# Attention and two MLPs in one kernel: the second Mish matmul by seven block products, its weights streamed from DRAM

## The diff under test

From the third group on (7 of 9), the product of the 256 x 2048 block of g by the 2048 x 512 weights is split into 2 x 2 blocks and made by seven block products (Winograd's form of Strassen's method) in place of eight. A block product is 8 chunks of K by 3 terms, each a matmul of 256 columns: 168 matmuls in place of 96 of 512 columns. The four sums of the blocks of g are made by VectorE for each Mish part, and the high and low halves then cover 7 blocks of 128 columns and not 4 (896 and not 512 elements a partition). Three accumulators in two banks take the products; ScalarE and VectorE add intermediate results between them.

The output weights no longer stay in SBUF. Group 0 uses them as they are split; they are also stored to a scratch in DRAM. GpSimd makes four sums of weight blocks for each of 8 chunks, once, and these are split and stored too. Group 1 (plain, 96 matmuls of 512 columns) loads its weights from the scratch. Each of the other seven groups loads 28 pieces of 256 KB through 8 buffers. GpSimd no longer splits four of the weight pieces; ScalarE and VectorE do. `PLAN` has a new order, and fewer warm-up transposes.

```diff
+PLAIN = 2
+A11, A22, A12, S1, S2, S4, S3 = 1, 2, 3, 4, 5, 6, 0
+T3, T2, T4, T1, B11, B12, B21, B22 = range(8)
+B_BLOCKS = 8
+HALF = DM // 2
+N_CH = F2C // 2
+IN_X, IN_Y, IN_Z = 0, 1, 2
+def in_pairs(a, b, to):
+    return [((a, b, c, to), (a, b, c + 1, to)) for c in range(0, N_CH, 2)]
+def x_and_z(c):
+    return [((A11, B11, c, IN_X), (S1, T1, c, IN_Z))]
+FIRST_Y = in_pairs(S2, T2, IN_Y)
+FIRST_XZ = [x for c in range(N_CH) for x in x_and_z(c)]
+OTHERS = in_pairs(S3, T3, IN_Y) + in_pairs(A12, B21, IN_X) + in_pairs(A22, T4, IN_Y) + in_pairs(S4, B22, IN_Z)
+N_PR = len(FIRST_Y + FIRST_XZ + OTHERS)
+def products(r):
+    if r < GROUPS - 1:
+        return FIRST_Y + FIRST_XZ + OTHERS
+    return [x for i in range(N_CH // 2) for x in FIRST_Y[i:i + 1] + FIRST_XZ[2 * i:2 * i + 2]] + OTHERS
+def first_xz(r):
+    return len(FIRST_Y) if r < GROUPS - 1 else 1
+FIRST, Y_NEXT, X_LAST, Y_LAST, Z_LAST = 12, 16, 20, 24, 28
+WO_ROOMS = 8
+QUARTERS = ((1, 0), (0, 1), (0, 0), (1, 1))
...
-WARM = (33, 17, 2, 13, 9, 2, 3, 10, 5, 12, 3, 26, 3)
-WARM_EARLY = 8
+WARM = (33, 17, 6, 10, 6, 4, 3, 15, 23)
+WARM_EARLY = 7
...
-        MI_BANK = (BA, BB)
-        MO_BANK = (BA, BC)
+        MI_BANK = (BB, BD)
+        MO_PLACE = tuple(banks[:, bank, HALF * i:HALF * (i + 1)] for bank, i in ((BC, 0), (BA, 0), (BC, 1)))
...
+            def load_wo(r, s):
+                n = N_PR * (r - PLAIN) + s
+                if n >= WO_ROOMS:
+                    sp.wait_ge(mo_done, N_FIRST * PLAIN + n - WO_ROOMS + 1)
+                else:
+                    for i in range(4):
+                        sp.wait_ge(w2_stored[i], 64)
+                    sp.wait_ge(t_stored, 16 * N_CH)
+                    sp.wait_ge(mo_done, N_FIRST * PLAIN)
+                room, ((_, b, c, _), (_, b2, c2, _)) = n % WO_ROOMS, products(r)[s]
+                if c == c2:
+                    first = min(b, b2)
+                    of = wd[c, :, first:first + 2]
+                else:
+                    of = wd[c:c + 2, :, b].rearrange("u r p n -> r u p n")
+                sp.dma_start(wo[:, room], of).then_inc(wo_in[room], 16)
...
-            def w2_split(piece):
-                room, came = room_of(piece)
-                raw, n = raw_of(piece), SPLIT_BY_POOL.index(piece) + 1
-                pool.wait_ge(w_in[room], 16 * came)
-                pool.tensor_scalar(raw, raw, S_W, 0.0, ALU.mult, ALU.add).then_inc(w2_scaled, 1)
-                pool.wait_ge(w2_scaled, n)
-                pool.tensor_scalar(WH[:, piece], raw, 1.0, 0.0, ALU.mult, ALU.add).then_inc(w2_hi, 1)
-                pool.wait_ge(w2_hi, n)
-                pool.tensor_tensor(WL[:, piece], raw, WH[:, piece], ALU.subtract).then_inc(w2_lo, 1)
+            def t_sums(c):
+                b11, b12, b21, b22 = (t_raw[:, i] for i in range(4))
+                t2, t4, t1 = (t_own[:, i] for i in range(3))
+                pool.wait_ge(t_in, 16 * (c + 1))
+                if c == 0:
+                    wait_split(pool, ROOMS[OWN][-1])
+                else:
+                    pool.wait_ge(t_lo, 2 * c)
+                pool.tensor_tensor(t1, b12, b11, ALU.subtract).then_inc(t_sum, 1)
+                pool.tensor_tensor(b12, b22, b12, ALU.subtract).then_inc(t_sum, 1)
+                pool.wait_ge(t_sum, 4 * c + 1)
+                pool.tensor_tensor(t2, b22, t1, ALU.subtract).then_inc(t_sum, 1)
+                pool.wait_ge(t_sum, 4 * c + 3)
+                pool.tensor_tensor(t4, b21, t2, ALU.subtract).then_inc(t_sum, 1)
...
-            def mish_out(r, i, part):
...
-                for m in (2 * part, 2 * part + 1):
-                    for term, (a, b) in enumerate(TERMS):
-                        mm = pe.matmul(banks[:, MO_BANK[i]], (gT_hi, gT_lo)[a][:, m, P * i:P * (i + 1)], w2o(b, m),
-                                       start=(m == 0 and term == 0), stop=(m == F2C - 1 and term == 2))
-                if part == 7:
-                    mm.then_inc(mo_done, 1)
...
+            def mish_out(r, s):
+                n = N_PR * (r - PLAIN) + s
+                (a, b, c, to), (a2, b2, c2, to2) = products(r)[s]
+                if s == 0 and r < GROUPS - 1:
+                    pe.wait_ge(a_done, TPG * (r + 1) + 1)
+                elif s == 0:
+                    pe.wait_ge(c_done, 3 * (r - PLAIN) - 1)
+                elif s == first_xz(r) and r < GROUPS - 1:
+                    pe.wait_ge(a_done, TPG * (r + 1) + 2)
+                elif s == first_xz(r):
+                    pe.wait_ge(c_done, 3 * (r - PLAIN))
+                elif s == FIRST:
+                    pe.wait_ge(v_done, r - PLAIN + 1)
+                elif s == Y_NEXT:
+                    pe.wait_ge(x_kept, r - PLAIN + 1)
+                elif s == X_LAST:
+                    pe.wait_ge(u_done, r - PLAIN + 1)
+                elif s == Y_LAST:
+                    pe.wait_ge(c11_done, r - PLAIN + 1)
+                if s < FIRST and to == to2:
+                    pe.wait_ge(g_lo, N_MI * r + c2 + 1)
+                room = n % WO_ROOMS
+                pe.wait_ge(wo_in[room], 16 * (n // WO_ROOMS + 1))
+                for i, (blk, chunk, place_of, unit) in enumerate(((a, c, to, int(c == c2 and b > b2)), (a2, c2, to2, int(c != c2 or b2 > b)))):
+                    for term, (x, y) in enumerate(TERMS):
+                        mm = pe.matmul(MO_PLACE[place_of], (gT_hi, gT_lo)[x][:, chunk, blk], wo[:, room, unit, y],
+                                       start=(s in (0, first_xz(r)) and i == 0 and term == 0),
+                                       stop=((s < FIRST and c2 == N_CH - 1 and (i == 1 or c == c2) or s + 1 in (Y_NEXT, X_LAST, Y_LAST, Z_LAST) and i == 1)
+                                             and term == 2),
+                                       skip_group_check=True)
+                mm.then_inc(mo_done, 1)
...
+            def g_sums(r, n):
+                at = N_MI * (r + 1) + n
+                g = gbuf[:, n % 2].rearrange("r (b n) -> r b n", n=P)
+                dve.wait_ge(mish_done, at + 1)
+                at -= N_MI * PLAIN
+                dve.tensor_tensor(g[:, S1:8:3], g[:, 0:2], g[:, A22:A12 + 1], ALU.add).then_inc(g_summed, 1)
+                dve.wait_ge(g_summed, at + 1)
+                dve.tensor_tensor(g[:, S3], g[:, A11], g[:, 0], ALU.subtract).then_inc(g_sum_done, 1)
+                dve.tensor_tensor(g[:, S2:S4 + 1], g[:, S1:8:3], g[:, A11:S1 + 1:3], ALU.subtract).then_inc(g_sum_done, 1)
             def g_low(r, n):
                 dve.wait_ge(g_hi, N_MI * (r + 1) + n + 1)
-                if r < 0 and n in (0, 4):
-                    wait_split(dve, ROOMS[2 + n // 4][-1])
-                dve.scalar_tensor_tensor(out=gT_lo[:, 2 * n:2 * n + 2].rearrange("r c n -> r (c n)"), in0=gbuf[:, n % 2],
-                                         scalar=S_G, in1=gT_hi[:, 2 * n:2 * n + 2].rearrange("r c n -> r (c n)"),
-                                         op0=ALU.mult, op1=ALU.subtract).then_inc(g_lo, 1)
+                if r < 0:
+                    for room in gt_rooms(1, n):
+                        wait_split(dve, ROOMS[room][-1])
+                blocks = 4 if r < PLAIN - 1 else 7
+                dve.scalar_tensor_tensor(out=gT_lo[:, n, 0:blocks].rearrange("r b n -> r (b n)"), in0=gbuf[:, n % 2, 0:blocks * P],
+                                         scalar=S_G, in1=gT_hi[:, n, 0:blocks].rearrange("r b n -> r (b n)"), op0=ALU.mult,
+                                         op1=ALU.subtract).then_inc(g_lo, 1)
...
+            def plus(to, place_of, other):
+                return dve.scalar_tensor_tensor(out=to, in0=MO_PLACE[place_of], scalar=1.0 / OUT_SCALE, in1=other, op0=ALU.mult,
+                                                op1=ALU.add)
+            def add_v(r):
+                dve.wait_ge(x_kept, r - PLAIN + 1)
+                plus(v_sum, IN_Y, kept).then_inc(v_done, 1)
+            def add_u(r):
+                dve.wait_ge(mo_done, mo_before(r) + Y_NEXT)
+                plus(u_sum, IN_Y, kept).then_inc(u_done, 1)
+            def quarter(r, i):
+                wait(dve, stored[i % 2], 16 * (2 * r + i // 2))
+                if i == 1:
+                    dve.wait_ge(u_done, r - PLAIN + 1)
+                    dve.wait_ge(mo_done, mo_before(r) + X_LAST)
+                    plus(osb[:, 1], IN_Z, u_sum).then_inc(c_done, 1)
+                elif i == 2:
+                    dve.wait_ge(mo_done, mo_before(r) + Y_LAST)
+                    plus(osb[:, 0], IN_Y, kept).then_inc(c_done, 1)
+                else:
+                    dve.wait_ge(mo_done, mo_before(r) + Z_LAST)
+                    plus(osb[:, 1], IN_Z, v_sum).then_inc(c_done, 1)
...
+            def keep_x(r):
+                act.wait_ge(mo_done, mo_before(r) + FIRST)
+                wait(act, c_done, 3 * (r - PLAIN))
+                act.activation(kept, MO_PLACE[IN_X], ACT.Copy, scale=1.0 / OUT_SCALE).then_inc(x_kept, 1)
...
```

More of the change, by code:

```diff
@@ L32 @@
 N_W2I = N_W2O = DM * FF2 // P // PIECE
[L33 to L40, removed]
-FIRST_KEYS = 256
```

(271 more changed lines are left out.)

179 lines of the change are left out of this document (97 added, 82 removed), and 226 rows, old and new, of the table TIMES.

## The computation

```python
def _moe2_ref(x, w_in, w_out) -> np.ndarray:
    h = x @ w_in
    sp = np.where(h > 20.0, h, np.log1p(np.exp(np.minimum(h, 20.0))))
    g = h * np.tanh(sp)
    return (g @ w_out).astype(np.float32)
```

## Baseline

| | before |
|---|---|
| time, median of 3 runs | 745.79 us (745.68 to 746.2) |
| profiled execution, time | 746.14 us |
| profiled execution, span | 744.0 us |
| PE busy | 736.7 us (99%), 6922 matmuls |
| PEld busy (weight loads) | 515.2 us (69%) |
| DVE busy / ACT busy / POOL busy | 365.3 / 369.6 / 158.2 us |
| read from DRAM / written | 26.74 / 4.72 MB |
| granted TensorE clock | 1.0 of full speed |

### One profiled run, no edit

How to read it: one execution, slowest core, us unless ns; L and a number is a source line. 1 busy time by engine, 2 the same in 40 slices (tenths; PEclk the granted TensorE clock), 3 DMA queues, 4 the chain that set the end, 5 groups by cost and what they waited for, 6 DMA issues and landing times.

```text
span 744.0 us, 16485 instructions
## 1 busy us (share of the span) xinstructions
PE 736.7 (99%) x6922; PEld 515.2 (69%) x6922; DVE 365.3 (49%) x787; ACT 369.6 (50%) x826; POOL 158.2 (21%) x253
## 2 busy tenths in 40 slices
PE   8999999999999999999999999999999999999998
PEld 8578856686577756785678657775777567856773
DVE  5998767435733474335543566235433653243110
ACT  5768854465535543455445653455345543542231
POOL 4541284520122003401021023311110110000000
PEclk9999999999999999999999999999999999999999
DMA  8418331120000011200001001100000000000000
GB/s 300 133 48 287 115 116 42 52 71 15 16 16 1 15 48 47 80 2 22 2 15 30 15 15 46 40 31 1 16 1 15 1 2 15 2 15 15 1 15 29
DMA packets 16121, 32.52 MB, mean 44 GB/s; under 512 B 1968, under 2 KB 5552, under 8 KB 16048
## 3 DMA queue, kind: packets, MB, share of 16 engines
q1 hardware_dynamic: 16048, 31.47, 13.0%
HBM read 26.74 MB, written 4.72 MB: 42 GB/s over the span
## 4 chain that ended last, share of the span: by engine, by line
PE 97%; DVE 1%; ACT 1%; POOL 0%; issue 0%; DVEq 0%; ACTq 0%; POOLq 0%
PE banks L837 26%; PE banks L856 25%; PE banks L818 13%; PE banks L794 12%; PE banks L745 6%; PE banks L770 5%; PE banks L731 4%; PE banks L807 2%; PE banks L865 2%; PE banks L720 2%; DVE nmax L926 0%; POOL prob L641 0%; DVE WL L958 0%; DVE pT_lo L938 0%; DVE xTl L946 0%; ACT pT_hi L1100 0%
## 5 line engine op out<-in xcount | busy, mean ns | idle before, releaser
L837 PE MATMUL banks<-x2T_hi,WH 128*128 128x256 f16 x576 | 157.1, 273 | 0.0
L837 PE MATMUL banks<-x2T_lo,WH 128*128 128x256 f16 x576 | 157.0, 273 | 0.0
L837 PE MATMUL banks<-x2T_hi,WL 128*128 128x256 f16 x576 | 157.0, 273 | 0.0
L641 POOL TENSOR_SCALAR prob<-prob,rinv 128x64 f32<-128x64 f32 (+8 forms) x144 | 80.6, 572 | 352.0 <-DVE rinv L932 352.0
L938 DVE TENSOR_TENSOR pT_lo<-banks,pT_hi 128x512 f16<-128x512 f32 (+2 forms) x128 | 73.1, 571 | 118.5 <-ACT pT_hi L1100 117.9
L1100 ACT ACTIVATE pT_hi<-banks 128x512 f16<-128x512 f32 (+2 forms) x128 | 64.2, 501 | 100.3 <-PE banks L745 76.9
L1090 ACT ACTIVATE prob<-banks,nmax 128x64 f32<-128x64 f32 (+8 forms) x144 | 75.1, 526 | 74.8 <-DVE nmax L926 48.7
L856 PE MATMUL banks<-WH,gT_hi 128*128 128x512 f16 x288 | 109.3, 380 | 0.0
L856 PE MATMUL banks<-WH,gT_lo 128*128 128x512 f16 x288 | 109.2, 379 | 0.0
L856 PE MATMUL banks<-WL,gT_hi 128*128 128x512 f16 x288 | 109.2, 379 | 0.0
L1023 DVE SCALAR_TENSOR_TENSOR gT_lo<-gbuf,gT_hi 128x512 f16<-128x512 f32 x72 | 51.2, 721 | 99.6 <-ACT gT_hi L1173 99.6
(11 more groups left out here) (102 smaller groups left out, 1240.1 us busy)
## 6 DMA issues: line engine op xcount, KB each, us to landing
w_raw<-w SPq DMA_DIRECT2D x12, 512.0 KB, 6.4
out<-osb SPq DMA_DIRECT2D x18, 256.0 KB, 2.1
q_raw<-q SPq DMA_DIRECT2D x16, 256.0 KB, 3.0
k_raw<-k SPq DMA_DIRECT2D x12, 288.0 KB, 3.0
v_raw<-va SPq DMA_DIRECT2D x12, 256.0 KB, 2.9
ln_raw<-w SPq DMA_DIRECT2D x6, 512.0 KB, 3.6
own_raw<-w SPq DMA_DIRECT2D x4, 512.0 KB, 5.2
solu<-w SPq DMA_DIRECT2D x2, 512.0 KB, 5.3
```

What stands on the lines that cost most here:

```text
L641: pool.tensor_scalar(of, of, rinv[:, u % 2, i:i + 1], S_X, ALU.mult, ALU.mult).then_inc(norm_done, 1)
L837: mm = pe.matmul(banks[:, MI_BANK[n % 2], G * j:G * (j + 1)], w2i(b, c, m), (x2T_hi, x2T_lo)[a][:, c], start=(c == 0 and i == 0), stop=(c ...
```

## A guess before measuring

The prediction took TensorE to bound the kernel all the way. It summed 745.8 - 16.7 (shorter products) + 1 (slips) + 1 (last group's wait) - 0.3 (last store) to about 730.5 us, between 726 and 737 us.

## On the chip

New time over old: 0.9952, so close to no change.

| | before | after |
|---|---|---|
| time, median of 10 runs | 746.25 us (745.68 to 746.68) | 742.25 us (740.89 to 744.84) |
| ratio, 95% interval | | 0.9952 (0.994 to 0.9965) |
| profiled execution, time / span | 746.14 / 744.0 us | 741.89 / 739.5 us |

The kernel became faster by 4.0 us, where 15 to 16 were forecast. The spread of its runs grew from 1.0 to 3.9 us.

What follows compares the result with a forecast made beforehand.

Steps and rivals of the forecast that it cites:

- A group takes 18.3 us in place of 20.7, seven groups give 16.7 us: Second Mish product: 168 x 0.109 us replaces 96 x 0.216 us of TensorE time, 2.4 us less a group, 16.7 us overall.
- The rest is hidden, with about 1 us of slips: Work added beside TensorE, some 80 us on VectorE (48% to about 65%), was expected hidden, costing about 1 us.
- The added sums and wider halves: Per Mish part: low half from 0.72 to 1.26 us, high half likewise, sums perhaps 0.9 us more on VectorE; 56 parts.
- The last group waits about 1 us: Last group: nothing else fills the wait while one accumulator is evicted and added before the next product; about 1 us.
- The last store is half as large and gives back 0.3 us: End of the kernel: the last store, half as large, was to give back 0.3 us.
- Eight buffers cover the loads: Weight loads: 20 loads fall 2.7 us behind; eight buffers' 4.6 us lead covers this, less 2 to 3 us of landing.
- The strongest way to the other side: half the rate, 3 us a group, 751 us: Loads at half rate or queueing starve each of seven groups 3 us and more: 751 us; chance of slower 0.07.

## Looking back

### Why the prediction was wrong

**The main cause.** The seven products save what was forecast, 16.8 us of TensorE's work by the starts of all matmuls, and 14.8 us come back as waits of TensorE that the kernel before did not have. Weight loads that land late are the largest single part that was measured: with the buffers filled once and no load after that, the kernel took 737.8 us in place of 742.25, 4.5 us less. That they are late *because* the product got shorter is shown too: with 154 matmuls put back, the same removal gave 1.7 us (753.1 in place of 754.8 us), and TensorE's gaps for loads in the last group shrank from 2.66 to 0.39 us. Most of the rest sits in waits for VectorE, whose cause is shown only in part.

**"A group takes 18.3 us in place of 20.7, seven groups give 16.7 us": right.** The matmuls of 256 columns followed one another every 0.109 us, those of 512 every 0.216 us, as in the profile before; 169.6 us in place of 186.4.

**The fewer warm-up transposes: left out of the sum, and they gave nothing.** 21 of them less are 2.3 us; waiting in the first 100 us rose by 2.6 us. The two cancel, as if the transposes had only filled waits; no run put them back.

**"The rest is hidden, with about 1 us of slips": this step failed.** TensorE was busy for 100 of 100 us before, from which I took that whatever is cut from it is gained. That reading says that nothing else bound *at that pace*; it does not say how much faster the others could go. Three measurements size it. With TensorE's work put back (154 more matmuls), the kernel took 754.8 us and not 742.25: only 12.5 of 16.8 us counted. With the loads left out as well, 15.3 of 16.8 counted (753.1 against 737.8 us). And at equal work in this product the new structure costs 8.2 us over the kernel before, 6.5 us of them without any later load. The added sums and wider halves, which I had watched, were not it: without them VectorE did 80 us less and the time was 742.5 us. Their sizes were near: 1.10 us and not 1.26 for a wider low half, 1.16 and not 0.9 us for the sums of a part.

**Where the 6.5 us sit.** With the work put back and no later loads, the waits are 8.4 us longer than before by the starts of the matmuls, and the spans of the profiled executions differ by 5.8 us. 2.0 us of added waits lie in the first 100 us, where the 2.3 us of missing transposes offset them. 3.7 us come between 100 and 200 us, before any group uses seven products; there TensorE waits mainly for VectorE's chain of SoLU and norm. 2.8 us come after 650 us: 1.24 us behind the same chain at 673 us, and two waits in the last group, 0.26 us for the low half of g and 1.10 us between two accumulators. These are the windows from 105 to 120 us, the kernel before first, then after (busy us of PE, PEld, DVE, ACT, POOL, clock, DMA share, GB/s):

```profile
105.00:120.00 15.00, 15.00 (x82) 7.60 (x81) 11.33 (x26) 6.22 (x14) 9.91 (x7) 1.00 0.13 37
```

```profile
105.00:120.00 15.00, 13.87 (x78) 7.42 (x77) 13.04 (x33) 8.79 (x20) 1.65 (x2) 1.00 0.32 100
```

VectorE is busy for 13.0 of 15 us and not 11.3, GpSimd for 1.7 and not 9.9: part of the splitting of the last weight pieces has moved from GpSimd to VectorE. That cannot be the whole cause. In the kernel after the same pair of waits stands at 193 us, where VectorE is no busier than before (12.0 of 16 us, and 12.1 before), and again at 664 us, where no weight is split:

```profile
PE banks L1099 <- DVE stat L1228: 0.7, 1, 0.7
PE banks L1018 <- DVE solu L1248: 0.7, 1, 0.7
```

By the starts each of the two is 0.84 us, and they are as long in the kernel without the sums and the wider halves of g. Taking the first token tile first changed only where TensorE waited (737.6 against 737.8 us, both without later loads). What the three places share is the chain itself and the new order of the steps around it; no run restored that order or the splitting, so the cause of these waits stays open.

**"The last group waits about 1 us": too small.** The eviction between two accumulators did cost 1.10 us (start to start, less the usual distance). Beside it stood 0.81 us for the low half of g and four gaps, 2.66 us, for loads: 4.6 us in all. Nothing else is left there to fill them. With eight products in this group alone none of it was left and the last matmul started 1.8 us earlier, though the end was 741.9 us all the same, as copying out both tiles at once took 2.1 us more.

**"The last store is half as large and gives back 0.3 us": near.** From the start of the last matmul to the end of the span it was 3.5 us before and 3.0 us after, 0.5 us less. (The terms of the sum as written add up to 730.8 us and not 730.5, which changes nothing here.)

**"Eight buffers cover the loads": wrong, and short even by its own figures.** A lead of 4.6 us less 2 to 3 us of landing leaves 1.6 to 2.6 us, and the loads were to fall 2.7 us behind; no term of the sum stood for the difference. The inputs were too good as well, 330 GB/s at full use and 2 to 3 us of landing. In the kernel before a store of 256 KB landed after 2.1 us, but a weight load of 512 KB took 6.4 us in the median. This is the window of the last group after the change:

```profile
716.00:730.00 14.00, 12.42 (x113) 10.67 (x111) 4.25 (x8) 2.03 (x4) 0.00 (x0) 1.00 0.86 265
```

265 / 0.86 = 308 GB/s, so a load of 0.262 MB needs 0.85 us where its six matmuls need 0.655 us; and landing took 3.9 us in the median of all 196 loads and 6.9 at most, against a lead of seven steps, 4.6 us. It grew with the number of such loads in flight: a load issued when none of the others was under way landed after 3.1 us in the median (31 loads), with five under way after 6.2 us (12 loads). By these figures 20 loads fall 3.9 us behind and the lead less the median landing is 0.7 us, an estimated 3.2 us short; the gaps were 2.66 us.

The fit in the Trainium skill, "DMA: Bandwidth & Descriptors", section "Anatomy of one DMA — SWDGE (gpsimd) path", 2.0 us plus the bytes over 436 GB/s, would give an estimated 2.6 us for such a load; it is stated for DMAs issued from GpSimd. Here, on the SyncE queue, the shortest of 196 loads took 2.5 us, close to it, and the median 3.9 us.

**"The strongest way to the other side: half the rate, 3 us a group, 751 us": did not happen.** The mechanism, loads that queue behind one another, was real, and it cost 4.5 us over the whole kernel. In the middle groups other steps stand between the products, and only two gaps of over 0.2 us for loads are seen there, 0.37 us at 439 us and 0.73 us at 511 us.

The Trainium skill, "Perfetto Trace Analysis", section "Identifying the Most-Contended Engine", says that matmul busy time is no good measure of how close a kernel is to the roofline, and names MFU (the share of peak arithmetic) and the busy share of weight loads instead. On the first point the rows agree: TensorE was busy for 99% before and 98% after, though 14.8 us of waiting had come in. The weight loads went from 69% to 76%, with 7405 of them in place of 6922. The added waits show in the chain that ended last, which went from 97% TensorE to 84%.

### What to carry to other kernels

A fixed order of steps that keeps one engine busy all the time may be balanced for that pace only. Before a cut in that engine's work is counted as gained, put the work back in the changed kernel (dummy matmuls) and see how much of it is paid: here 12.5 of 16.8 us, and with it put back the new structure stood 8.2 us above the kernel before, which leaves a gain of about 4 us. For weights that stream, compare the landing time with several loads in flight, not that of one, with the lead of the buffers, and do so where nothing else fills the gaps: in the last group.

### What was not expected of the hardware

Loads of 256 KB in runs of 1 or 2 KB moved at about 308 GB/s at full use (265 GB/s at a share of 0.86), while the kernel's first loads, whose weight pieces come in runs of 4 KB, reach 373 GB/s, here in the kernel before:

```profile
6.00:18.00 12.00, 11.42 (x153) 9.97 (x152) 7.74 (x23) 7.67 (x26) 7.70 (x13) 1.00 1.01 373
```

Streaming 51 MB of weights also went with less even times: ten runs spread over 3.9 us, where ten of the kernel before spread over 1.0 us and four without the later loads over 1.0 us.

After the added wait of 2.6 us at 39 us, where TensorE stood idle for VectorE's low half of the probabilities, the profile of the kernel after shows a stretch of 3.4 us, from 43 us on, at half the clock (1.2 GHz). In that stretch TensorE ran mostly warm-up transposes, 15 of them in 3.4 us. The wait alone does not bring it: a kernel without later loads and with the first token tile first had the same wait of 2.5 us and full clock throughout. Whether the stretch costs time is open. That kernel's profiled execution took 737.91 us, and 737.99 us was taken by the one without later loads alone, which had the stretch. But of the ten runs of the kernel after, the four at full clock took 741.5 to 742.5 us, and the six with a mean clock of 0.998 or 0.999 took 740.9 to 744.8 us, 743.5 in the median. The window of the first 100 us after the change, with the clock behind the busy times:

```profile
0.00:100.00 100.00, 94.56 (x1006) 74.29 (x1007) 78.69 (x157) 73.81 (x160) 35.51 (x63) 0.98 0.45 157
```
